# Weighing one step behind the turn, flipping a step later, and block maxima in quarters

### What does this kernel compute?

```python
# 1. attention: B, H, S, D = 4, 8, 768, 64; blocks of 32 keys, window of 16
k_sum = k.reshape(B, H, 24, 32, D).max(axis=3)      # block maxima of the keys
v_sum = v.reshape(B, H, 24, 32, D).mean(axis=3)     # block means of the values
scores_l = where(|i - j| < 16, scale * q @ k.T, -1e9)
scores_s = scale * q @ k_sum.T + log(32)
a = softmax(concatenate([scores_l, scores_s]))
x = (a @ concatenate([v, v_sum])).reshape(3072, 512)
# 2. routed experts: logits = x @ w_gate (8 experts of 384 tokens each), greedy
#    assignment by sorted logit, then out[mask] = relu(x[mask] @ w1[e]) @ w2[e]
# 3. slots: logits = x @ phi (32 slots); slot inputs = softmax over tokens.T @ x,
#    two layers per expert, out = softmax over slots @ slot_out
```

### What was edited?

In the attention loop TensorE weighs step n - 1 in turn n, flips step n - 2, and alternates the order of flip and turn by parity; the gate's products move with it. ScalarE and VectorE follow the same shift, and ScalarE's exponentials are split 3 and 5 around a copy. The maxima of 32-key blocks, taken on VectorE in two halves of two head pairs, are taken for later batches in four quarters over four steps. At the tail the second layer's last experts run in one piece ahead of the first column half's later combinations.

```diff
--- before.py
+++ after.py
@@ -666,23 +666,28 @@
             sum_windows(0, 7, 4, 8)
             join_windows(0, 7)
             score(2)
-            for n in range(NN):
-                turn(n)
-                if n == 1:
+            for n in range(NN + 1):
+                if n > 0:
+                    weigh(n - 1)
+                if n == 2:
                     pe.wait_ge(s["vsum_kept"], 1)
-                if n > 0:
-                    flip(n - 1)
-                if n + 3 < NN:
-                    score(n + 3)
-                gating = n > 0 and n % 2 == 0
-                if n > NN - 4:
-                    weigh(n)
-                if gating:
-                    gate_parts(n // 2 - 1)
-                if n <= NN - 4:
-                    weigh(n)
-                if gating:
-                    gate_sum(n // 2 - 1)
+                if n % 2 == 1:
+                    if n > 1:
+                        flip(n - 2)
+                    turn(n)
+                    if n + 3 < NN:
+                        score(n + 3)
+                    if n > 2:
+                        gate_parts((n - 3) // 2)
+                else:
+                    if n > 2:
+                        gate_sum((n - 4) // 2)
+                    if n < NN:
+                        turn(n)
+                    if n > 1:
+                        flip(n - 2)
+                    if n + 3 < NN:
+                        score(n + 3)
                 if n % NT in (2, 4) and n // NT < B - 1:
                     pe.wait_ge(s["masked"], 2 * (n + 2) + 2)
                     if n % NT == 2:
@@ -1004,12 +1009,10 @@
                     combine(twin(m) + 4, m % 6, 0, HD, HD)
 
             first_halves(0, 6)
-            layer2(1, 3, 5)
+            layer2(1, 3, E)
             first_halves(6, 9)
-            layer2(1, 5, E)
-            first_halves(9, 10)
             spread_slots(1)
-            first_halves(10, HALVED // 2)
+            first_halves(9, HALVED // 2)
             for m in range(HALVED // 2):
                 pe.wait_ge(s["comb_odd"] if m % 2 else s["comb_even"], (HALVED // 2 + m - 6) // 2 + 1)
                 combine(twin(m), m % 6, HD, DM, 0)
@@ -1074,22 +1077,24 @@
             keep_windows(0, 7)
             exps(1, range(H))
             for n in range(NN):
+                if n > 2 and n % 2 == 0:
+                    take_logits((n - 4) // 2)
+                keep(n)
+                if n > 1:
+                    store_x(n - 2)
+                if n + 2 < NN:
+                    exps(n + 2, range(3))
                 if n > 2 and n % 2 == 1:
-                    take_logits(n // 2 - 1)
-                keep(n)
-                if n > 0:
-                    store_x(n - 1)
+                    keep_parts((n - 3) // 2)
                 if n + 2 < NN:
-                    exps(n + 2, range(H // 2))
-                if n > 0 and n % 2 == 0:
-                    keep_parts(n // 2 - 1)
-                if n + 2 < NN:
-                    exps(n + 2, range(H // 2, H))
+                    exps(n + 2, range(3, H))
                 if n % NT == 2 and n // NT < B - 1:
                     keep_windows(n // NT + 1, s_bank(n + 2))
-            store_x(NN - 1)
+            take_logits((NN - 4) // 2)
+            store_x(NN - 2)
             keep_parts(NN // 2 - 1)
             take_logits(NN // 2 - 1)
+            store_x(NN - 1)
 
 
             R = slice(0, TB * SLOTS)
@@ -1207,9 +1212,9 @@
                            ).then_inc(s["comb_even"], 1)
 
             keep_slots(0)
-            halves(0, 0, 10)
+            halves(0, 0, 6)
             keep_slots(1)
-            halves(0, 10)
+            halves(0, 6)
             halves(1)
 
 
@@ -1224,6 +1229,14 @@
                 w.tensor_reduce(kmax[:, 2 * hv:2 * hv + 2, :],
                                 view(k_s, 2 * hv * SP_ + PAD, [[SP_, 2], [BLOCK, NB], [1, BLOCK]]),
                                 X, ALU.max).then_inc(s["kmax_ready"], 1)
+
+            def kmax_quarter(b, p):
+                hv = p // 2
+                dve.wait_ge(k_in[0], 16 * b + 16)
+                dve.wait_ge(s["kmax_spread"], 2 * b - 1 + hv)
+                m = w.tensor_reduce(kmax[:, p, :], view(k_s, p * SP_ + PAD, [[BLOCK, NB], [1, BLOCK]]), X, ALU.max)
+                if p % 2 == 1:
+                    m.then_inc(s["kmax_ready"], 1)
 
             def tables(inst, n):
                 inst.then_inc(s["tables_step"], 1)
@@ -1312,21 +1325,24 @@
             kmaxes(1, 0)
             keep_vsum(0, 7)
             masks(2)
-            for n in range(NN):
+            for n in range(NN + 1):
                 if n > 0:
-                    keep_x(n - 1)
+                    norms(n - 1)
+                if n > 1:
+                    keep_x(n - 2)
                 if n + 3 < NN:
                     masks(n + 3, n)
-                norms(n)
-                if n == NN - 3:
+                if n == NN - 2:
                     dve.wait_ge(s["g_out"], EARLY // 2)
                     prefer(0, EARLY, early_go)
-                if n == NN - 2:
+                if n == NN - 1:
                     early_go(first_hits(0, EARLY))
                 if n == 0:
                     kmaxes(1, 1)
-                if n % NT in (1, 2) and 0 < n // NT < B - 1:
-                    kmaxes(n // NT + 1, n % NT - 1)
+                if n % NT == NT - 1 and n // NT < B - 2:
+                    kmax_quarter(n // NT + 2, 0)
+                if n % NT < 3 and 0 < n // NT < B - 1:
+                    kmax_quarter(n // NT + 1, n % NT + 1)
                 if n % NT == 4 and n // NT < B - 1:
                     keep_vsum(n // NT + 1, s_bank(n + 2))
                 if n == 3 * NT:
@@ -1594,9 +1610,9 @@
                                   ).then_inc(s["comb_odd"], 1)
 
             take_spread(0)
-            halves(0, 1, 11)
+            halves(0, 1, 9)
             take_spread(1)
-            halves(0, 11)
+            halves(0, 9)
             halves(1)
```

### What does the profiler show before the change?

One profiled execution on the slowest core, in us unless ns is written; L12 is line 12 of the kernel. 1 busy time (PEld: TensorE's weight loads), 2 busy tenths in 40 slices (PEclk: granted clock), 3 DMA queues, 4 the chain that ended last, 5 costly groups with the idle time before them and its releaser, 6 DMA issues.

```text
span 655.4 us, 13032 instructions
## 1 busy us (share of the span) xinstructions
PE 579.9 (88%) x4854; PEld 328.3 (50%) x4854; DVE 295.8 (45%) x1125; ACT 202.1 (31%) x660; POOL 116.7 (18%) x157
## 2 busy tenths in 40 slices
PE   3889888732499999999999999999999999998994
PEld 2666666621354464455455445446446546544453
DVE  4868687757735424533733643642440210001323
ACT  4988888810111131032022013113103113112112
POOL 5726333010200201202202022020110111002000
PEclk9999999975589999999999999999999999998997
DMA  8977661158513161460452331313043226307998
GB/s 357 415 295 255 243 250 52 67 230 356 199 65 129 48 257 29 153 256 3 146 188 100 128 98 80 126 51 129 21 158 129 83 97 258 128 3 260 403 370 278
DMA packets 22303, 112.99 MB, mean 172 GB/s; under 512 B 2608, under 2 KB 9392, under 8 KB 15600
## 3 DMA queue, kind: packets, MB, share of 16 engines
q1 hardware_dynamic: 16032, 98.97, 39.0%
q0 software_dynamic: 2768, 7.08, 3.8%
q10 hardware_dynamic: 3456, 6.29, 2.5%
HBM read 99.35 MB, written 12.98 MB: 171 GB/s over the span
## 4 chain that ended last, share of the span: by engine, by line
PE 79%; DVE 12%; issue 3%; DMA 2%; ACT 1%; POOL 1%; DVEq 0%; SPq 0%; POOLq 0%
PE ps L820 28%; PE ps L852 24%; DVE sc L1248 3%; PE ps L584 3%; PE ps L946 2%; DVE hit L1415 2%; PE ps L972 2%; PE ps L614 2%; PE ps L626 2%; PE ps L710 2%; PE ps L754 1%; PE ps L761 1%; PE ps L716 1%; DVE xo L1266 1%; PE ps L985 1%
## 5 line engine op out<-in xcount | busy, mean ns | idle before, releaser
L820 PE MATMUL ps<-xT,w1s 128*128 128x384 f32 x512 | 191.9, 509 | 0.0
L852 PE MATMUL ps<-w2s,hT 128*128 128x512 f32 x384 | 174.7, 600 | 0.0
L820 PEld LDWEIGHTS ps<-xT,w1s 128*128 128x128 f32 x512 | 90.5, 192 | 47.4 <-issue 5.4
L852 PEld LDWEIGHTS ps<-w2s,hT 128*128 128x128 f32 x384 | 69.7, 190 | 71.6 <-issue 69.3
L1099 ACT ACTIVATE hT<-ps 128x384 f32<-128x384 f32 x92 | 43.6, 489 | 158.8 <-PE ps L820 146.5
L1041 ACT ACTIVATE sc<-sc,nmax 128x120 f32<-128x120 f32 x192 | 73.2, 386 | 3.3 <-DVE nmax L1248 3.2
L521 POOL DMA_INDIRECT xg<-x_rows,idx x24 | 29.2, 1215 | 199.8 <-DVE idx L1383 166.7
L1099 ACT ACTIVATE yb<-ps 128x512 f32<-128x512 f32 x24 | 14.3, 597 | 123.1 <-PE ps L852 123.1
L1248 DVE CUSTOM_DVE_ANT_0 sc<-ps,mask 128x120 f32<-128x120 f32 x192 | 41.2, 273 | 8.2 <-PE ps L584 5.1
L1415 DVE TENSOR_TENSOR hit<-rm,piv 128x768 bf16<-128x768 f32 (+1 forms) x35 | 39.1, 1118 | 1.2
L1099 ACT ACTIVATE xT<-ps 128x384 f32<-128x384 f32 (+2 forms) x32 | 14.0, 490 | 79.0 <-PE ps L754 41.2
(11 more groups left out here) (251 smaller groups left out, 659.4 us busy)
## 6 DMA issues: line engine op xcount, KB each, us to landing
w1s<-w SPq DMA_DIRECT2D x8, 2048.0 KB, 7.5
w2s<-w SPq DMA_DIRECT2D x8, 2048.0 KB, 7.6
units<-v SPq DMA_DIRECT2D x7, 2048.0 KB, 11.9
units<-v SPq DMA_DIRECT2D x10, 1024.0 KB, 10.3
vwin<-vw SPq DMA_DIRECT2D x8, 1024.0 KB, 12.6
x_rows<-xo ACTq DMA_DIRECT2D x24, 256.0 KB, 3.5
vwin<-vw SPq DMA_DIRECT2D x2, 2048.0 KB, 12.2
out<-units SPq DMA_DIRECT2D x16, 256.0 KB, 3.3
```

Source lines behind the costliest of these rows:

```text
L820: i = mm(ps[:, 2 + fc % 2, 0:CAP], lhsT=w1s[:, c, fc * P:(fc + 1) * P], rhs=xT[:, c, :], start=c == 0, stop=c == DC - 1)
L852: i = mm(ps[:, 4 + j, :], lhsT=hT[:, fc, j * P:(j + 1) * P], rhs=w2s[:, fc, :], start=fc == 0, stop=fc == FC - 1)
```

### What were the times without the change?

| what | us |
|---|---|
| median of the runs | 657.47 |
| the profiled execution's own time | 657.2 |
| its span | 655.4 |
| PE, ACT, DVE busy over the span | 579.9, 202.1, 295.8 |
| 20 to 50 us: PE, ACT, DVE busy | 25.29, 26.79, 22.10 |
| 110 to 140 us: PE, ACT, DVE busy | 21.45, 19.42, 21.02 |
| attention, `weigh` on PE, 24 steps (L614) | 28.0 |
| attention, last weighted sum begins | 132.93 |
| tail: second-layer products L972, 48 records, at 636.13 | 2.80 |
| tail: combination L985, 4 records, at 638.86 | 1.13 |
| tail: second half's spread L979, at 639.91 | 0.70 |

### What happened to the run time?

Slower: a run takes 0.82% more time than it did.

The change makes the kernel slower: 661.51 us (661.16 to 661.93 in four runs, 664.96 in the profiled one) against 657.21 us, a ratio of 1.0082 (95% interval 1.006 to 1.0105). The profiled run is 3.5 us above the median, so its trace shows more loss than the typical run has. Its granted TensorE clock, averaged over the span, was 0.948 of full speed, and 0.954 to 0.957 in the other four runs.

What follows compares the result with a forecast made beforehand. It took handovers between TensorE, ScalarE and VectorE, none full, to bound the attention steps. Shorter full steps save 6 us, with ends and tail at 0: 657.5 - 6 = 651.5 us, range 646.5 to 657.5 us.

Steps and rivals of the forecast that it cites:

- None is full: the step waits on handovers: Middle of the attention stage: TensorE, ScalarE and VectorE share the bound, the busiest at 25.38 and 26.07 of 30 us.
- The flip's wait goes: Attention loop: a flip no longer stands right behind its normalization, a wait costing TensorE 10.0 us in 11 places.
- From 4.8 to about 4.5 us over the 20 or so full steps is 6 us: Attention steps: without the wait for normalized rows, ScalarE bounds next at 4.2 to 4.4 us a step; 6 us saved.
- Taking the block maxima in quarters: VectorE in attention: quarters spread a half-size maximum of 0.87 us on the chain, worth perhaps 1 to 2 us.
- The ends of the stage keep their length: End of attention: the chain from the last weighted sum to the last logits stays the same, so no added time.
- The strongest rival: Attention steps: later turn copy delays ScalarE's exponentials, 0.15 us or more a step, 661 us; slower by over 0.5%: chance 0.11.
- The tail at zero: Second layer at the tail: spread starts up to 1.1 us earlier, three early stores held back; 0 in the sum.

### Why was the prediction wrong?

The forecast was 651.5 us, 6 us faster; the kernel became 4.3 us slower.

**"None is full: the step waits on handovers": right.** From 79.70 to 88.43 us of the kernel before, ScalarE was busy for 8.41 of 8.73 us and TensorE for 7.71; over 20 to 135 us each was busy for 96 of 115. The idle time of 17 us that the prediction gave TensorE is 18.6 us by the trace.

**The flip's wait goes: right.** TensorE's wait for the normalized rows ahead of the flip fell from 10.0 to 1.5 us between 30 and 140 us.

**"From 4.8 to about 4.5 us over the 20 or so full steps is 6 us": right in kind, too large.** With the load wait described below taken away, the 18 steps from score 4 to score 22 took 86.5 us instead of 90.9. That is 4.4 us, or 0.24 us a step where 0.3 had been put; a step went from 5.05 to 4.81 us. Of the flip's wait only a part was gained, since others grew: between 22 and 125 us TensorE now waited 4.4 us for ScalarE's logits (0.8 before) and 4.3 us for the copies that the gate's products read (1.2 before). Taking the block maxima in quarters, alone in the kernel before, gave 0.5 us over the same stretch of the trace, where 1 to 2 us had been put. The prediction had also read 0.87 us as the length of a half-size maximum; that was its share of the chain, and the instruction takes 1.74 us.

**The main cause, missed altogether: the value sums of the next batch came ahead of their data.** The prediction followed the weighing, the flip and the gate and gave no term to what stood behind them on TensorE. In the kernel before, the sums stood behind a weighing and gate products, at 31.61, 61.61 and 92.88 us, and their values had landed at 31.37, 61.23 and 91.90, just ahead. The change took these pieces away, so TensorE reached the sums at 28.22, 61.60 and 91.02 us, while the values landed at 31.08, 62.15 and 93.18. The last two of these loads are issued only after the last normalization of the batch that holds the buffer, and were issued 2.6 and 0.8 us later than before. TensorE waited 2.99, 0.69 and 2.30 us, 6.0 us in all. Over the sums behind the two long waits the granted clock averaged 0.54 and 0.56, so that they took 3.43 and 3.40 us instead of 1.92.

Three runs show it. With only this wait removed, by summing values already in place, the kernel took 656.75 us, the ratio to the kernel before going from 1.0082 to 1.0001; score 22 started at 108.8 us instead of 116.8. With the sums put one weighing and one flip later the kernel took 658.04 us. And in the kernel before, moving nothing but the sums to right behind the score made it 667.2 us, a ratio of 1.015.

How much of this is the wait and how much the lower clock differs from run to run. Two runs of the kernel after with an average granted clock of 0.956 took 661.19 and 661.51 us; six later runs of the kernel before at the same 0.956 took 656.64 to 659.08 us. So the typical loss stands without a lower average clock, and the slowed sums seem to be an extra that the profiled run shows.

**"The ends of the stage keep their length": wrong.** This keeps the kernel without the load wait from being faster than the one before. The windows run from score 23 to the first routing product: length, busy time of PE, PEld, DVE, ACT and POOL, granted clock, DMA share, GB/s. The first is the kernel before. The others carry the lag to the end: the kernel after with the old tail, with its sums later, as it is, and with its sums freed of their wait.

```profile
119.41:140.04 20.63, 13.46 (x261) 10.34 (x261) 13.21 (x45) 10.43 (x41) 1.54 (x4) 0.99 0.23 77
124.49:146.78 22.29, 14.38 (x265) 11.12 (x265) 13.90 (x46) 10.62 (x42) 1.54 (x4) 0.93 0.19 73
117.80:140.53 22.73, 14.82 (x265) 11.16 (x265) 13.89 (x46) 10.63 (x42) 1.54 (x4) 0.89 0.19 72
125.05:148.68 23.63, 15.72 (x265) 11.92 (x265) 13.90 (x46) 10.49 (x42) 1.54 (x4) 0.86 0.18 67
115.31:139.83 24.52, 16.61 (x265) 12.57 (x265) 13.90 (x46) 10.62 (x42) 1.54 (x4) 0.78 0.17 67
```

The records show what one more step of lag leaves over when the scores run out: four TensorE products, which is one flip. TensorE's idle time, the length less its busy time, is 7.2 us before and 7.9 us in each of the four others. The rest of the growth, 0.9 to 3.2 us, is TensorE's busy time. The flip is 0.66 us of that, and the busy time rises as the granted clock falls from 0.93 to 0.78. Part of TensorE's waiting is for copies that stand behind VectorE's one-off work: 1.61 us at 138.68 in the trace after, behind the first experts' preferences. One such wait comes before score 23, 1.74 us at 119.58, behind VectorE's tables. With it the step from score 22 to 23 takes 6.5 us without the load wait, where the step two earlier took 5.2. Putting the old order back for the last three steps gave no gain, 663.53 us. Why the clock fell earlier in some of these traces was not settled.

**The strongest rival, "weighing now stands ahead of the turn, so the copy of the turn reaches ScalarE later": its time was near (661 us), its reason was not.** ScalarE's wait for the turn did grow, from 5.4 to 13.1 us. But it was 5.8 us with the sums put one weighing and one flip later, the order of weighing and turn being the same. With the load wait gone it was still 10.6 us, yet the loss was gone. Two pairs of steps without sums took 9.42 and 8.95 us after the change, and 9.70 and 8.73 us before it: no slower together.

**The tail at zero: not contradicted.** With the tail's old order put back the kernel took 663.62 us, ratio 1.0109, so no cost of the new tail is seen. A small gain or loss is within the noise.

### What carries over to other kernels?

When an order is changed to hide one wait, list everything that stood behind the moved pieces, and ask of each what it reads and when that lands: here products without any part in the change had stood 0.2 to 1.0 us behind the landing of their load. An idle stretch of 2 to 3 us on TensorE can be paid twice, once as the wait and again in the products after it. A pipeline that lags a step more gains in the middle and pays at its end, so the sum needs a term for both.

### What did the hardware show?

The price of the idle stretches was larger than had been thought of. In the profiled runs with a wait ahead of the value sums, eight waits of 2.0 to 3.3 us were each followed by sixteen products that took 3.18 to 3.64 us, at a granted clock of 0.50 to 0.58. Behind five waits of 0.69 to 1.25 us the same products took 1.92 or 1.93 us. In between, the outcome varied: after TensorE's wait of 1.74 us at 119.58 the kernel after worked from 120.20 to 127.10 us at a granted clock of 0.51, while the kernel with its sums freed of their wait has the same wait of 1.74 us at 111.58 and a granted clock of 1.00 from there to 129 us.

In the kernel before with early sums, 6.5 us of waits for the values, 3.9 us of slower sums and 2.8 us of scores that wait for GpSimd's copies add up to 13.2 us. From score 4 to 22 its trace is 12.2 us longer than that of the kernel before, and its runs lost 10.7 us.
